# Attention and feed-forward on one core: PV with v_hi and v_lo in one stationary tile, denominators from sums over chunks

**Profile.** The page is one execution under the profiler, slowest core; times in us unless marked ns, Lnnn a source line. Parts: engine busy times, 40 slices in busy tenths (PEclk is TensorE's granted clock), DMA queues, the critical chain, the costliest instruction groups (busy, mean ns, idle before and its releaser), DMA issues.

```text
span 742.5 us, 9494 instructions
## 1 busy us (share of the span) xinstructions
PE 719.8 (97%) x3566; PEld 634.5 (85%) x3566; DVE 539.6 (73%) x812; ACT 351.1 (47%) x475; POOL 88.4 (12%) x70
## 2 busy tenths in 40 slices
PE   8999888999999999999999999999999999999997
PEld 8555577888899899999999989999999999999996
DVE  3788799999985788798957688888976586553000
ACT  4988456656656525555634445454635341111000
POOL 3333243333243100000000000000000000000000
PEclk9999999999999999999999999999999999999999
DMA  5245367777677566556646356556645345667642
GB/s 126 56 130 134 90 226 243 245 246 222 217 246 245 180 208 206 162 188 201 196 140 199 118 169 202 185 176 207 200 139 189 128 144 198 218 225 249 222 170 75
DMA packets 118238, 135.90 MB, mean 183 GB/s; under 512 B 69328, under 2 KB 94352, under 8 KB 112048
## 3 DMA queue, kind: packets, MB, share of 16 engines
q1 hardware_dynamic: 117232, 131.16, 54.9%
q0 software_dynamic: 960, 4.13, 1.8%
HBM read 104.60 MB, written 30.67 MB: 182 GB/s over the span
## 4 chain that ended last, share of the span: by engine, by line
PE 81%; DVE 11%; issue 3%; DMA 2%; ACT 1%; SPq 1%; ACTq 0%
PE acc_ps L362 18%; PE acc_ps L363 18%; PE acc_ps L364 18%; PE o_ps L337 4%; PE s_ps L322 4%; PE s_ps L323 4%; PE o_ps L352 3%; PE o_ps L353 3%; PE o_ps L354 3%; DMA qk_nat<-in_k 2%; DVE prob_lo L616 2%; PE qk_ps L307 2%; DVE g_hi L678 1%; DVE e_sb L675 1%; PE yt_ps L419 1%
## 5 line engine op out<-in xcount | busy, mean ns | idle before, releaser
L362 PE MATMUL acc_ps<-x_hi,w_pair 128*128 128x448 f32 x384 | 141.6, 369 | 8.5 <-DVE g_lo L680 7.8
L362 PE MATMUL acc_ps<-g_hi,w_pair 128*128 128x448 f32 x384 | 141.0, 367 | 0.0
L363 PE MATMUL acc_ps<-g_lo,w_pair 128*128 128x448 f32 x384 | 140.5, 366 | 0.0
L363 PE MATMUL acc_ps<-x_lo,w_pair 128*128 128x448 f32 x384 | 140.5, 366 | 0.0
L364 PE MATMUL acc_ps<-g_hi,w_pair 128*128 128x448 f32 x384 | 140.4, 366 | 0.0
L364 PE MATMUL acc_ps<-x_hi,w_pair 128*128 128x448 f32 x384 | 140.4, 366 | 0.0
L505 ACT ACTIVATE prob<-s_ps,tanh_scale 112x896 f32<-112x896 f32 x78 | 78.6, 1008 | 69.5 <-PE s_ps L323 64.7
L536 ACT ACTIVATE e_sb<-acc_ps 128x448 f32<-128x448 f32 x64 | 34.8, 544 | 160.2 <-PE acc_ps L364 160.2
L508 ACT ACTIVATE prob<-prob,cap_sb 112x896 f32<-112x896 f32 x84 | 87.8, 1045 | 2.7
L362 PEld LDWEIGHTS acc_ps<-x_hi,w_pair 128*128 128x128 f32 x384 | 72.1, 188 | 16.9 <-issue 9.8
L616 DVE TENSOR_TENSOR prob_lo<-prob,prob_hi 112x896 fp32r<-112x896 f32 x72 | 83.0, 1152 | 2.5
(11 more groups left out here) (69 smaller groups left out, 1001.1 us busy)
## 6 DMA issues: line engine op xcount, KB each, us to landing
w_pair<-w_split SPq DMA_DIRECT2D x48, 768.0 KB, 4.8
w_pair<-w_split SPq DMA_DIRECT2D x36, 1024.0 KB, 5.0
w_split<-w_pair SPq DMA_DIRECT2D x16, 768.0 KB, 5.4
w_split<-w_pair SPq DMA_DIRECT2D x12, 1024.0 KB, 6.4
w_raw<-in_moe_w_in SPq DMA_DIRECT2D x16, 384.0 KB, 3.9
w_raw<-in_moe_w_out SPq DMA_DIRECT2D x12, 512.0 KB, 4.3
qk_nat<-in_q SPq DMA_DIRECT2D x48, 112.0 KB, 4.9
qk_nat<-in_k SPq DMA_DIRECT2D x48, 112.0 KB, 5.0
```

The costliest lines, as they stand in the source:

```text
L362: nc.tensor.matmul(acc[:, 0:S], wh, rows_hi(a), start=first and a == 0, stop=False)
L363: nc.tensor.matmul(acc[:, 0:S], wh, rows_lo(a), start=False, stop=False)
```

**Timings so far.**

- Time, median of 3 runs: 742.88 us
- Time of the profiled execution: 744.41 us
- Its span: 742.5 us
- TensorE matmul (PE) busy: 719.8 us, 97%
- TensorE weight load (PEld) busy: 634.5 us, 85%
- VectorE (DVE) busy: 539.6 us, 73%
- ScalarE (ACT) busy: 351.1 us, 47%
- GpSimd (POOL) busy: 88.4 us, 12%
- TensorE clock granted, mean: 0.996 of full speed

**Task.**

```python
# B, H, S, D = 4, 12, 448, 64; d_model 768, d_ff 2048; float32
scores = q @ k.T / sqrt(D)                     # per batch and head
scores = cap * tanh(scores / cap)              # cap = 30
attn = exp(scores - max) / (sum(...) + 1e-9)
x = (attn @ v) laid out as (B * S, H * D)      # 1792 x 768
h = x @ w_in
g = where(h > 0, h, exp(min(h, 0)) - 1)        # elu
out = g @ w_out
```

**Patch.**

`v_hi` and `v_lo` of a head now stand side by side in the 128 columns of one stationary tile, `v_pair`. The rounded and the low probabilities each pass it once: two matmuls a chunk instead of three. The first 64 partitions of the PSUM tile then hold the products with v_hi, the other 64 those with v_lo (and the product of both low parts, which was left out before). ScalarE copies the second half out and VectorE adds it to the first. The denominators are formed from a sum of the four chunks of probabilities on VectorE, split into high and low parts, and two matmuls a head with a tile of ones, into the bank that the transposes of y had; those share one bank with the transposes of q and k. The rounding of the probabilities goes from VectorE to ScalarE. The elu is max(h, exp(-relu(-h)) - 1): the relu is a new ScalarE instruction, and VectorE's clamp goes. Hidden tiles come four to a head in the first four heads, and the output tiles in quarters over the other eight. Attention of batch 0 keeps its PV. Cut to its core:

```diff
+QUARTER = KF // 4
+def quarters(first, count):
+    items = []
+    for n in range(first, first + count):
+        items.append(("y", n // 4, n % 4))
+        if n % 4 == 0 and n:
+            items.append(("yt", n // 4 - 1))
+    return items
 GAPS = (
-    [[[("h", 0), ("yt", -1)], [("h", 1)], [("h", 2)]]]
-    + [[[("h", t)], [("h", t + 1)], [("h", t + 2)]] for t in (3, 6, 9, 12)]
-    + [[[], [("h", 15)], []]]
-    + [[[("y", c, 0)], [("yt", c - 1)] if c else [], [("y", c, 1)]] for c in range(CO - 1)]
-    + [[[], [("yt", CO - 2)], [("y", CO - 1, 0), ("flush",), ("y", CO - 1, 1)]]]
+    [[[("h", 0), ("yt", -1)], [("h", 1)], [("h", 2), ("h", 3)]]]
+    + [[[("h", t)], [("h", t + 1)], [("h", t + 2), ("h", t + 3)]] for t in (4, 8, 12)]
+    + [[quarters(3 * n + u, 1) for u in range(3)] for n in range(7)]
+    + [[[], [], quarters(21, 2) + [("flush",)] + quarters(23, 1)]]
 )
-FIRST_GAPS = [[[("h", 0), ("h", 1)], [], [("h", 2)]]] + GAPS[1:]
-LAST_GAPS = GAPS[:-1] + [[[], [("yt", CO - 2)], [("y", CO - 1, 0), ("y", CO - 1, 1), ("yt", CO - 1)]]]
+FIRST_GAPS = [[[("h", 0), ("h", 1)], [("h", 2)], [("h", 3)]]] + GAPS[1:]
+LAST_GAPS = GAPS[:-1] + [[[], [], quarters(21, 3) + [("yt", CO - 1)]]]
...
-        v_hi = [sb(f"v_hi{i}", [T, NT, P], F32R) for i in range(2)]
-        v_lo = [sb(f"v_lo{i}", [T, NT, P], F32R) for i in range(2)]
+        v_pair = [sb(f"v_pair{i}", [T, NT, 2, D], F32R) for i in range(2)]
+        ones_half = [sb(f"ones_half{i}", [T, P], F32R) for i in range(2)]
         prob = [sb(f"prob{u}", [T, 2, S]) for u in range(2)]
         prob_hi = [sb(f"prob_hi{u}", [T, 2, S], F32R) for u in range(2)]
         prob_lo = [sb(f"prob_lo{u}", [T, 2, S], F32R) for u in range(2)]
+        sums = [sb(f"sums{u}", [T, S]) for u in range(2)]
+        sum_hi = sb("sum_hi", [T, S], F32R)
+        sum_lo = sb("sum_lo", [T, S], F32R)
+        o_lo = [sb(f"o_lo{i}", [D, S]) for i in range(2)]
...
-        qk_ps = pb("qk_ps", [P, 512])
+        t_ps = pb("t_ps", [P, 512])
         s_ps = pb("s_ps", [P, 2, 512])
         o_ps = [pb(f"o_ps{i}", [P, 512]) for i in range(2)]
         acc_both = pb("acc_ps", [P, 2, 512])
         acc_ps = [acc_both[:, i, :] for i in range(2)]
-        yt_ps = pb("yt_ps", [P, 512])
+        den_ps = pb("den_ps", [P, 512])
...
+            def o_free(n):
+                if n < H:
+                    wait(pe, denom_copied, n + 1)
+                else:
+                    pe.wait_ge(x_added, n - H + 1)
             def prob_v(m):
                 n, u = m // 2, m % 2
                 i = n % 2
                 if u == 0:
-                    pe.wait_ge(v_ready, n + 1)
-                    wait(pe, denom_copied, n - 1)
-                pe.wait_ge(prob_lo_ready, m + 1)
+                    pe.wait_ge(v_ready, n - H + 1)
+                    o_free(n - 2)
+                pe.wait_ge(prob_lo_ready, m - FIRST + 1)
                 for j in range(2):
                     c = 2 * u + j
-                    vh, vl = v_hi[i][:, c, :], v_lo[i][:, c, :]
-                    nc.tensor.matmul(o_ps[i][:, 0:S], vh, prob_hi[u][:, j, :], start=c == 0, stop=False)
-                    nc.tensor.matmul(o_ps[i][:, 0:S], vh, prob_lo[u][:, j, :], start=False, stop=False)
-                    last = nc.tensor.matmul(o_ps[i][:, 0:S], vl, prob_hi[u][:, j, :], start=False, stop=c == NT - 1)
+                    both = v_pair[i][:, c, :, :].rearrange("p a d -> p (a d)")
+                    nc.tensor.matmul(o_ps[i][:, 0:S], both, prob_hi[u][:, j, :], start=c == 0, stop=False)
+                    last = nc.tensor.matmul(o_ps[i][:, 0:S], both, prob_lo[u][:, j, :], start=False, stop=c == NT - 1)
                 last.then_inc(pv_done, 1)
+            def denominators(n):
+                if n % 2 == 0:
+                    pe.wait_ge(recip_ready, n)
+                pe.wait_ge(sum_lo_ready, n - H + 1)
+                nc.tensor.matmul(den_ps[:, 0:S], ones_half[n % 2][:, :], sum_hi[:, :], start=n % 2 == 0, stop=False)
+                nc.tensor.matmul(den_ps[:, 0:S], ones_half[n % 2][:, :], sum_lo[:, :],
+                                 start=False, stop=n % 2 == 1).then_inc(den_done, 1)
...
+            def output(m, c, quarter):
+                w = KF + 2 * c + quarter // 2
+                if quarter % 2 == 0:
+                    weights_here(m, w)
+                if c == 0 and quarter == 0:
+                    pe.wait_ge(g_ready, m * KF + KF - 1)
+                if c == 0 and quarter == 3:
+                    pe.wait_ge(g_ready, (m + 1) * KF)
+                if quarter == 0 and c >= 2:
                     pe.wait_ge(y_copied, m * CO + c - 1)
-                product(acc_ps[c % 2], w, range(HALF), lambda a: g_hi[:, h * HALF + a, :],
-                        lambda a: g_lo[:, h * HALF + a, :], h == 0, h == 1).then_inc(chunk_done, 1)
+                at = quarter // 2 * HALF
+                first = quarter % 2 * QUARTER
+                last = product(acc_ps[c % 2], w, range(first, first + QUARTER), lambda a: g_hi[:, at + a, :],
+                               lambda a: g_lo[:, at + a, :], quarter == 0, quarter == 3)
+                if quarter % 2:
+                    last.then_inc(chunk_done, 1)
...
+                pe.wait_ge(qk_lo_ready, heads_turned[0])
                 for t in range(NT):
-                    last = nc.tensor.transpose(yt_ps[0:T, t * P:(t + 1) * P],
+                    last = nc.tensor.transpose(t_ps[0:T, t * P:(t + 1) * P],
                                                y_cols[c % 2][:, t * T:(t + 1) * T], ident[:, :])
...
+                        n = b * H + H - 1
+                        prob_v(2 * n)
+                        prob_v(2 * n + 1)
+                        denominators(n)
...
                     scores(2 * n + 1)
                     if s:
                         prob_v(2 * (n - 1) + 1)
+                        denominators(n - 1)
...
+            def round_prob(m):
+                u = m % 2
+                act.wait_ge(prob_ready, m + 1)
+                act.wait_ge(pv_done, m - 1)
+                nc.scalar.copy(prob_hi[u][:, :, :], prob[u][:, :, :]).then_inc(prob_hi_ready, 1)
+            def round_sum(n):
+                act.wait_ge(sums_ready, 3 * (n - H + 1))
+                wait(act, den_done, n - H)
+                nc.scalar.copy(sum_hi[:, :], sums[0][:, :]).then_inc(sum_hi_ready, 1)
+            def copy_low(n):
                 act.wait_ge(pv_done, 2 * n + 2)
-                if i == 0:
-                    wait(act, x_split, (b - 1) * PAIRS + s // 2 + 1)
-                nc.scalar.copy(x_raw[mine, s // 2, :], o_ps[i][mine, 0:S]).then_inc(o_copied, 1)
+                wait(act, x_added, n - H - 1)
+                nc.scalar.copy(o_lo[n % 2][:, :], o_ps[n % 2][D:P, 0:S]).then_inc(o_lo_copied, 1)
...
             def exp_hidden(m, t):
                 a = m * KF + t
+                e = e_sb[t % 2]
                 act.wait_ge(chunk_done, m * CHUNKS + t + 1)
-                if t >= 2:
-                    act.wait_ge(g_ready, a - 1)
-                nc.scalar.activation(e_sb[t % 2][:, :], acc_ps[t % 2][:, 0:S], ACT.Exp).then_inc(e_ready, 1)
+                wait(act, g_ready, a - 1)
+                nc.scalar.activation(e[:, :], acc_ps[t % 2][:, 0:S], ACT.Relu, scale=-1.0).then_inc(neg_ready, 1)
+                act.wait_ge(neg_ready, a + 1)
+                nc.scalar.activation(e[:, :], e[:, :], ACT.Exp, scale=-1.0).then_inc(e_ready, 1)
...
+                    if s:
+                        round_sum(n - 1)
                     soft_exp(2 * n)
                     gap(b, plan[s][0])
+                    round_prob(2 * n)
                     gap(b, plan[s][1])
                     soft_exp(2 * n + 1)
+                    round_prob(2 * n + 1)
                     if s:
-                        copy_out(b, s - 1)
-                    for item in plan[s][2]:
-                        if item[0] == "flush":
-                            copy_out(b, s)
-                        else:
-                            gap(b, [item])
+                        copy_low(n - 1)
+                    gap(b, plan[s][2])
...
-            def round_v(b, s):
-                i, n = s % 2, b * H + s
-                cols = v_cols(i)
-                dve.wait_ge(v_loaded[i], 16 * (b * PAIRS + s // 2 + 1))
-                wait(dve, pv_done, 2 * (n - 1))
-                nc.vector.tensor_copy(v_hi[i][:, :, cols], v_nat[i][:, :, cols]).then_inc(v_hi_ready, 1)
-                dve.wait_ge(v_hi_ready, n + 1)
-                nc.vector.tensor_sub(v_lo[i][:, :, cols], v_nat[i][:, :, cols],
-                                     v_hi[i][:, :, cols].bitcast(F32)).then_inc(v_ready, 1)
-            def round_prob(b, s, u):
-                n2 = 2 * (b * H + s) + u
-                dve.wait_ge(prob_ready, n2 + 1)
-                wait(dve, pv_done, n2 - 1)
-                nc.vector.tensor_copy(prob_hi[u][:, :, :], prob[u][:, :, :]).then_inc(prob_hi_ready, 1)
```

(163 more changed lines are left out.)

12 lines of the change are left out of this document (1 added, 11 removed).

**After the run.** New time over old: 1.0441, so slower.

The changed kernel takes 775.86 us (median of 4 runs, 775.43 to 778.67) beside 742.99 us for the kernel before in the same runs: a ratio of 1.0441, with a 95% interval of 1.042 to 1.0462. It is slower by 33 us; the forecast was 735 us, with a range of 728 to 745 us.

The account below looks back on a forecast made before the run. The prediction took TensorE to bound the kernel beside a feed-forward, and summed 742.9 us - 14.1 us for fewer matmuls + 6 us for new waits = 734.8 us. It predicted 735 us, with a range of 728 to 745 us.

Parts of the forecast that it names:

- what the matmuls are worth: On TensorE's path in 36 heads: 72 fewer matmuls at 0.196 us each take off 14.1 us.
- the load of the other engines: Across the kernel: VectorE loses 95.9 us, gains about 112, net 16 more; ScalarE gains some 130 and isn't the bound.
- I allow 2 us in each of the three overlapped batches, 6 us: Beside the feed-forward: in-order streams and little VectorE slack cost TensorE some waits, 2 us a batch, 6 us in all.
- The rival in the forecast: In 36 heads: VectorE sets the pace, TensorE waits 22 us, giving 750 us; chance of slower by over 0.2%: 0.15.

**Why the prediction was wrong.**

**The main cause.** The change put VectorE's reciprocal on TensorE's path. It freed a bank of PSUM, TensorE's output memory, for the denominators by letting the transposes of y share the bank of those of q and k, and it inverts the denominators straight out of their one bank, in two halves placed in two heads. TensorE cannot write the next pair of denominators until both halves are done. In the last head of a batch the bank was held 13.4 us, and over the run TensorE waited 21.0 us for the reciprocal and 13.2 us for VectorE to copy the transposed y out to rows. With ScalarE copying the denominators to SBUF, 18 copies of 0.53 us, the kernel took 752.6 us in place of 775.9 us; with the transposes of y in the accumulators' banks as well ("both banks free" below) it took 740.5 us, beside 742.5 us for the kernel before. The two edits account for the whole loss.

The Trainium skill, "PSUM — Partial Sum Buffer", in its summary of rules for kernel authors, says to "Evacuate promptly", and gives PSUM's small size as the reason. The runs agree with the advice: in the same head the bank was held 13.4 us in the changed kernel and 3.0 us with both banks free.

**Right: what the matmuls are worth.** The forecast took 14.1 us off TensorE for 72 matmuls fewer. With both banks free TensorE's busy time is 705.7 us against 719.8 us before, 14.1 us less. In the changed kernel itself only 2.2 us of it showed, for the reason given under the clock below.

**Right as a net: the load of the other engines.** VectorE gained 16.5 us (forecast 16), ScalarE 118.6 us (forecast 130). In part this is luck. The additions and subtractions new on VectorE took 118.3 us, not 112; and ScalarE's sum left out the rounding of the sums, 20.4 us, and the copies out of PSUM that fell away, 18.7 us, which nearly cancel.

**Wrong: "I allow 2 us in each of the three overlapped batches, 6 us."** This is the step that failed: the forecast was 742.9 - 14.1 + 6 us, and the 6 us were to cover all new waits of TensorE. Its idle time grew by 33.9 us. The step took the waits for small friction between streams and named three. The wait of hidden tiles on the elu fell, from 7.8 to 4.7 us; that on the tanh in a batch's last head came, 3.4 us after 0.8; the bank that the transposes share brought 13.2 us of waits. The largest, 21.0 us for the reciprocal, was not named: the step did not ask of each new wait in TensorE's code when its releaser runs. The diff had `denominators` wait for `recip_ready`, with the reciprocal reading `den_ps`; its second half stands in VectorE's stream behind the next head's splits and sums. In the last head, where TensorE has about 3.6 us of its own work (16 matmuls 0.20 us apart and four short transposes) before the next denominators, that chain could have been read off the order of the calls.

**Wrong: nothing was allowed for the clock.** The same 3494 matmuls kept TensorE busy 717.6 us in the changed kernel and 705.7 us with both banks free, 11.9 us less. The mean granted clock was 0.982 in the one and 0.995 in the other, which by 0.982 x 774.2 against 0.995 x 774.2 is some 10 us, an estimate. The low stretches stand where the long waits are: around each of the five waits of over 3 us for the reciprocal or the copy to rows, a stretch of 4 us (8 us for the longest) has a granted clock of 0.57. Behind a 3 us wait for the reciprocal in a batch's last head, at 456 us, the matmuls start 0.37 us apart, at 1.2 GHz, the lower of the two levels. The Trainium skill, "TensorE: Matmul & The Clock Gate", on how the gate's oscillation bites in real kernels, describes waits between bursts of matmuls, there for a DMA, that bring the array back to its lower clock. The trace agrees here, with VectorE as what is waited for.

**The rival in the forecast.** The other side was drawn as VectorE becoming the pace of all heads, 0.6 us in each of 36, 750 us. The sign was right and the mechanism not: VectorE had 555.5 us of work in the kernel with both banks free, which took 740.5 us, and 556.1 us in the changed kernel; and with the second half of the reciprocal moved up right behind the first, with not one instruction less, the changed kernel took 757.4 us, 18.5 us less. The waits were few, 12 for the reciprocal and 5 for the copy to rows, of up to 5.7 us, and not one in each head.

**Why little is left of the 14 us.** With both banks free TensorE idles 33.0 us, 10.3 more than before, among it 7.3 us for the low parts of the sums. Span by span of the profiled runs, 738.7 against 742.5: 14.1 us won less 10.3 us of new idling leave 3.8 us; by the medians of all runs it is 2.0 us. The order of the gaps had a hand in it: with the banks free and the old order the kernel took 749.4 us. The waits for the sums were not isolated, so how much of the 10.3 us they carry stays open.

**What to carry to other kernels.**

When a change takes a PSUM bank for a new use, list for each bank who must finish reading before TensorE may write it again, and where that reader stands in its engine's stream; a slow operation split over two heads holds the bank through everything between its halves. Copy such a result out on an engine with room (0.53 us here) and let the slow operation read SBUF, or place it whole and early. Two waits in a row can hide each other: taking the wait for the copy to rows away alone gained under 2 us, that for the reciprocal alone 23 us, and both together 35 us, so a fix that gains nothing is judged only after looking where the wait went.

**What the runs showed that was not expected.**

The worth of the second bank, behind the first, came mostly as clock. From the run with the denominators copied out to that with the transposes of y moved too, TensorE's idle time fell only from 36.0 to 33.0 us, but its busy time from 715.0 to 705.7 us, with the mean granted clock going from 0.981 to 0.995. With the denominators copied out, the clock was low behind three of the five waits for the copy to rows, as these stretches show; with both banks free the only low stretch after the first 100 us is one of 4 us, at 213 us.

```profile
205.00:210.00 5.00, 5.00 (x16) 4.44 (x17) 3.57 (x6) 3.92 (x6) 0.68 (x1) 0.50 0.59 177
259.00:265.00 6.00, 5.03 (x14) 3.87 (x14) 5.26 (x9) 5.88 (x7) 0.00 (x0) 0.50 0.55 178
437.00:442.00 5.00, 4.07 (x11) 3.03 (x11) 4.72 (x9) 4.88 (x7) 0.00 (x0) 0.50 0.53 176
```

Two of these three waits took 1.86 and 1.85 us, and behind waits as long, at 263 and 447 us, the changed kernel kept the full clock. So the length of a wait alone did not decide it, and what did stays open.

The longest wait of the changed kernel, 5.75 us for the copy to rows, stands behind a VectorE step that took 3.23 us, where the median of its line is 1.08 us. GpSimd was at work on the low parts of the weights (L874) at the time:

```profile
205.90 2.68 POOL L874 TENSOR_TENSOR w_pair<-w_raw,w_pair 128x1024 fp32r<-128x1024 f32 x1 [4.12 <-ACT w_pair L593]
206.30 3.23 DVE L685 TENSOR_TENSOR prob_lo<-prob,prob_hi 112x896 fp32r<-112x896 f32 x1
...
211.05 0.98 PE L334 MATMUL t_ps<-ident,qk_nat 112*128 112x112 f32 x4 [5.75 <-DVE y_rows L785]
```

In the trace of the changed kernel 16 VectorE instructions stand out like this, over 0.5 us and 40% above the median of their line. Each overlaps such a GpSimd step, and all start between 92 and 231 us. The kernel before has 15 of them, so they are not what the change brought; no run takes the overlap away. They also explain why VectorE operations of one shape, 112 x 448 in float32, differ in their means: the first additions of the probabilities took 693 ns, the addition of the two sums 667 and the subtraction for the low part 619, but the medians are 625, 625 and 618 ns.

The reciprocal took 1547 ns from PSUM and 1548 ns from SBUF, so where it read made no difference to itself, only to TensorE:

```profile
L738 DVE RECIPROCAL denom<-den_ps 128x224 f32<-128x224 f32 x36 | 55.4, 1547 | 0.3
L738 DVE RECIPROCAL denom<-denom 128x224 f32<-128x224 f32 x12 | 18.5, 1548 | 0.3
```
